# Eight weight residues moved from GpSimd to VectorE, and the order of work at two turns of the second network changed

## What was changed

Three things are edited. The residues of weight tiles 0 to 7 are formed by VectorE, as one instruction of 1,024 columns, in place of two instructions of 512 columns on GpSimd, and tiles 5, 6 and 7 are scaled, rounded and split one step earlier. In rounds 0 and 1 of the second network the four remaining transposes stand one by one between the products, with their additions and copies moved to match; in round 2 product 5 stands ahead of the first `down_c`; the wait for the stored output is left out for the first gated tile. In each batch the last two input residues, and the last rounding, of the next batch are moved to an earlier place.

```diff
-W_STEP = ([14, 18, 24, 25, 26, 28, 29, 30] + [72 + 2 * j for j in range(8)]
+W_STEP = ([14, 18, 24, 25, 26, 27, 28, 29] + [72 + 2 * j for j in range(8)]
@@ TensorE
-            def products_4_3(q):
+            def product_4(q):
+                pe.wait_ge(part_ok, 4 * q + 1)
                 product(q, u_ps[1], A22, T4)
+
+            def product_3(q):
                 pe.wait_ge(part_ok, 4 * q + 2)
                 product(q, u_ps[0], S4, B22)
@@
-            for z in range(QUADS + 2):
+            product_1(0)
+            down(N1 + N2 - 1, (0, 1))
+            products_6_2(0)
+            down(N1 + N2 - 1, (2, 3))
+            product_5(0)
+            product_7(0)
+            extra_transposes(ys[0])
+            product_4(0)
+            product_3(0)
+            extra_transposes(ys[1])
+            product_1(1)
+            products_6_2(1)
+            product_5(1)
+            product_7(1)
+            extra_transposes(ys[2])
+            product_4(1)
+            product_3(1)
+            extra_transposes(ys[3])
+            for z in range(2, QUADS + 2):
                 if z == QUADS + 1:
                     down_globals((0, 1, 2))
                 if z < QUADS:
                     product_1(z)
-                if z == 0:
-                    down(N1 + N2 - 1, (0, 1))
-                if z < QUADS:
                     products_6_2(z)
-                if z == 0:
-                    down(N1 + N2 - 1, (2, 3))
-                if z >= 2:
-                    down_c(z - 2, (0,))
-                if z < QUADS:
+                if z == 2:
                     product_5(z)
-                if z == 1:
-                    extra_transposes(ys[0])
-                    extra_transposes(ys[1])
+                down_c(z - 2, (0,))
+                if 2 < z < QUADS:
+                    product_5(z)
                 if z < QUADS:
                     product_7(z)
-                if z == 1:
-                    extra_transposes(ys[2])
-                    extra_transposes(ys[3])
@@ VectorE
+            def weights_lo(j):
+                dve.wait_ge(whi_ok, j + 1)
+                v.tensor_tensor(w_lo[j][:, :], w_raw[W_SLOT[j]][:, :], w_hi[j][:, :].bitcast(f32),
+                                ALU.subtract).then_inc(wlo_ok, 1)
@@
+                if s - 1 in W_AT and W_AT[s - 1] < HALF:
+                    weights_lo(W_AT[s - 1])
                 if s in W_AT and W_AT[s] < 2 * HALF:
                     scale_up(W_AT[s])
@@
-                prepare[z + 3, 1], prepare[z + 3, 2] = [(x_low, b, 3)], [(x_low, b, 4)]
-                prepare[z + 4, 0], prepare[z + 4, 1] = [(x_low, b, 5)], [(x_low, b, 6)]
+                prepare[z + 3, 1], prepare[z + 3, 2] = [(x_low, b, 3)], [(x_low, b, 4), (x_low, b, 5)]
+                prepare[z + 4, 0] = [(x_low, b, 6)]
@@
+            add_y(ys[0], len(CH2) - 1)
             parts_11_and_u2(0)
-            y_sum(1, 0)
-            add_y(ys[0], len(CH2) - 1)
             add_y(ys[1], len(CH2) - 1)
             part_u3(0)
             parts_22_and_u4(0)
+            y_sum(1, 0)
             parts_12_and_21(0)
@@ ScalarE, high_g of rounds 0 and 1
-                        y_stored(act, TILES - 1)
+                        if q == 1:
+                            y_stored(act, TILES - 1)
@@ ScalarE, rounds z
-                if z == 1:
-                    for use in ys:
-                        extra_high(use)
+                if z < 2:
+                    extra_high(ys[2 * z])
+                if z == 0:
+                    extra_high(ys[1])
                 if 0 < z <= QUADS:
                     sigmoid(z - 1, 0)
+                if z == 1:
+                    extra_high(ys[3])
@@
-                    for i in ((0, 1, 2), (3, 4, 5))[r - 2]:
+                    for i in ((0, 1, 2), (3, 4, 5, 6))[r - 2]:
                         x_high(b, i)
-                if r == 0 and 1 < b <= BATCH:
-                    x_high(b - 1, 6)
@@ GpSimd
+                if j == HALF:
+                    pool.wait_ge(wlo_ok, HALF)
@@
-                if s - 1 in W_AT:
+                if s - 1 in W_AT and W_AT[s - 1] >= HALF:
                     weights_lo(W_AT[s - 1])
```

More of the change, by code:

```diff
@@ L844, in _ @@
                     product_1(z)
-                if z == 0:
-                    down(N1 + N2 - 1, (0, 1))
-                if z < QUADS:
                     products_6_2(z)
-                if z == 0:
-                    down(N1 + N2 - 1, (2, 3))
-                if z >= 2:
-                    down_c(z - 2, (0,))
-                if z < QUADS:
+                if z == 2:
                     product_5(z)
-                if z == 1:
-                    extra_transposes(ys[0])
-                    extra_transposes(ys[1])
+                down_c(z - 2, (0,))
+                if 2 < z < QUADS:
+                    product_5(z)
                 if z < QUADS:
                     product_7(z)
-                if z == 1:
-                    extra_transposes(ys[2])
-                    extra_transposes(ys[3])
-                if z >= 2:
-                    down_c(z - 2, (1, 2))
+                down_c(z - 2, (1, 2))
                 if z < QUADS:
-                    products_4_3(z)
-                if z >= 2:
-                    down_c(z - 2, (3,))
+                    product_4(z)
+                    product_3(z)
+                down_c(z - 2, (3,))
             down_globals((3,))
```

## The program it belongs to

```python
s_g = scale * q_g @ k_all.T;  out_g = softmax(s_g) @ v_all
s_ll = where(|i - j| <= 32, scale * q_l @ k_l.T, -1e9)
out_l = softmax(concat(scale * q_l @ k_g.T, s_ll)) @ concat(v_g, v_l)
x = concat(out_g, out_l), heads joined          # 4 x 576 x 512

xn = (x - mean) / sqrt(var + 1e-6) * g_ln       # first network
y = x + relu(xn @ w_ch1) @ w_ch2                # 512 -> 2048 -> 512

h = relu(y @ w_in)                              # second network, 512 -> 1024
conv = 3 taps along the sequence, one filter for each of the 1024 channels
out = (h * sigmoid(conv)) @ w_out               # 1024 -> 512
```

## Baseline

| | before |
|---|---|
| median of 3 runs | 709.19 us (708.36 to 709.33) |
| the profiled execution | 707.97 us, span 706.2 us |
| PE (TensorE matmul) busy | 674.0 us, 95% |
| DVE (VectorE) busy | 336.9 us, 48% |
| ACT (ScalarE) busy | 283.3 us, 40% |
| POOL (GpSimd) busy | 107.1 us, 15% |
| granted TensorE clock | 0.988 of full speed |
| chain that ended last | PE 75%, DVE 11%, ACT 5%, issue 4%, DMA 2%, POOL 2% |

### One profiled run, no edit

One profiled execution on the slowest core, in us unless ns is written; L12 is line 12 of the kernel. 1 busy time (PEld: TensorE's weight loads), 2 busy tenths in 40 slices (PEclk: granted clock), 3 DMA queues, 4 the chain that ended last, 5 costly groups with the idle time before them and its releaser, 6 DMA issues.

```text
span 706.2 us, 14744 instructions
## 1 busy us (share of the span) xinstructions
PE 674.0 (95%) x6089; PEld 575.5 (82%) x6090; DVE 336.9 (48%) x882; ACT 283.3 (40%) x572; POOL 107.1 (15%) x98
## 2 busy tenths in 40 slices
PE   8779799999999999999999999999979999898997
PEld 4558588878888888999999988888869889797986
DVE  3675435443543343111312221143378798888872
ACT  5556443434343143221212212124265666575652
POOL 0124400000000024312213040513400000000000
PEclk9899999999999999999999999999999999999999
DMA  9999454646531245216144463504310110210102
GB/s 318 381 366 343 159 212 169 218 139 220 169 135 34 90 137 179 90 66 188 38 122 136 138 168 116 167 17 163 124 60 0 65 60 1 78 46 0 60 1 74
DMA packets 65746, 92.68 MB, mean 131 GB/s; under 512 B 6928, under 2 KB 44048, under 8 KB 65168
## 3 DMA queue, kind: packets, MB, share of 16 engines
q1 hardware_dynamic: 65312, 91.22, 38.4%
q10 hardware_dynamic: 368, 0.52, 0.3%
HBM read 66.57 MB, written 25.17 MB: 130 GB/s over the span
## 4 chain that ended last, share of the span: by engine, by line
PE 75%; DVE 11%; ACT 5%; issue 4%; DMA 2%; POOL 2%; SPq 0%; ACTq 0%
PE u_ps L584 31%; PE y_ps L584 23%; PE s_ps L584 11%; PE t_ps L635 4%; PE o_ps L584 4%; DVE cv L1068 2%; DVE cv L1074 2%; POOL w_lo L1429 2%; DMA two<-in_kq 2%; DVE xc L1019 1%; ACT hc L1327 1%; ACT cv L1311 1%; DVE rows L1050 1%; DVE rows L1038 1%; DVE rows L1058 1%
## 5 line engine op out<-in xcount | busy, mean ns | idle before, releaser
L995 DVE SCALAR_TENSOR_TENSOR hb<-u_ps,hb 128x384 fp32r<-128x384 f32 (+1 forms) x48 | 28.9, 602 | 166.8 <-ACT hb L1267 166.8
L1267 ACT ACTIVATE hb<-u_ps 128x384 fp32r<-128x384 f32 (+1 forms) x48 | 25.3, 527 | 169.7 <-PE u_ps L584 169.7
L584 PE MATMUL u_ps<-xn,w_hi 128*128 128x256 f32 x448 | 85.7, 289 | 5.7 <-POOL w_lo L1429 5.6
L584 PEld LDWEIGHTS u_ps<-xn,w_hi 128*128 128x128 f32 x448 | 70.4, 190 | 9.7 <-POOL w_lo L1429 6.7
L584 PE MATMUL u_ps<-xb,w_hi 128*128 128x384 f32 (+1 forms) x256 | 72.2, 363 | 0.0
L995 DVE SCALAR_TENSOR_TENSOR h_lo<-u_ps,h_hi 128x256 fp32r<-128x256 f32 x56 | 23.8, 424 | 94.9 <-ACT h_hi L1267 94.9
L584 PE MATMUL u_ps<-xc,ws_hi 128*128 128x272 f32 x320 | 62.9, 291 | 5.7 <-DVE xc L1019 5.6
L1429 POOL TENSOR_TENSOR w_lo<-w_raw,w_hi 128x512 fp32r<-128x512 f32 x36 | 47.0, 1327 | 117.9 <-ACT w_hi L1242 85.4
L584 PE MATMUL u_ps<-xn,w_lo 128*128 128x256 f32 x224 | 63.2, 282 | 0.0
L584 PE MATMUL y_ps<-w_hi,hb 128*128 128x512 f32 x192 | 60.8, 397 | 0.0
L1068 DVE SCALAR_TENSOR_TENSOR cv<-rows,conv_sb,cv 128x544 f32<-128x544 f32 x64 | 50.0, 783 | 18.1 <-ACT cv L1311 16.9
(11 more groups left out here) (142 smaller groups left out, 1393.2 us busy)
## 6 DMA issues: line engine op xcount, KB each, us to landing
vv<-in_vx SPq DMA_DIRECT2D x16, 1300.0 KB, 9.2
two<-in_kq SPq DMA_DIRECT2D x15, 704.0 KB, 8.1
w_raw<-in_wall SPq DMA_DIRECT2D x18, 512.0 KB, 4.4
xn_parts<-xn SPq DMA_DIRECT2D x14, 512.0 KB, 4.8
xb<-xn_parts SPq DMA_DIRECT2D x14, 512.0 KB, 7.0
y_first<-y_sb SPq DMA_DIRECT2D x17, 256.0 KB, 4.5
yl<-y_first SPq DMA_DIRECT2D x17, 256.0 KB, 4.0
xr<-x_rows SPq DMA_DIRECT2D x17, 256.0 KB, 3.6
```

The source lines that it names most:

```text
L584: return nc.tensor.matmul(out, lhsT, rhs, start=start, stop=stop)
L995: v.scalar_tensor_tensor(out=lo, in0=u_ps[n % 2][:, 0:width], scalar=0.0, in1=hi.bitcast(f32), op0=ALU.max, op1=ALU.subtract).then_inc(hlo ...
L1267: nc.scalar.activation(h_parts(n)[0], u_ps[n % 2][:, 0:width], ACT.Relu).then_inc(hhi_ok, 1)
```

## On the chip

The kernel now needs 1.3% less time.

| | before | after |
|---|---|---|
| median | 709.01 us (708.36 to 709.33, 4 runs) | 699.88 us (698.49 to 700.0, 4 runs) |
| span of the profiled execution | 706.2 us | 696.7 us |

The ratio of after to before is 0.9868, with a 95% interval of 0.9851 to 0.9885: the kernel became faster by 9.1 us.

The account below looks back on a forecast made before the run. TensorE's order of work was taken to set the time, its idle time being what can be won. 4.5 - 0.5 + 3.5 + 3.5 = 11.0 us off 709.2 gives 698.2 us, between 694.5 and 703.5.

Parts of the forecast that it names:

- the three terms of the sum: Gains: start of the feed-forward part 4.5 less 0.5 us, passage into the second network 3.5, batch turns 3.5.
- the discount: Batch turns: of 5.6 us waiting for the last input residue only 3.5 counted, part returning as VectorE's and ScalarE's work.
- The passage into the second network: TensorE's waits of 0.82, 1.13 and 2.89 us before transposes and first gated tile: 3.5 of 4.84 us won.
- The first half of the mechanism: Passage into the second network: first gated tile goes without the last transposed tile's store, which held it; wait 2.89 us.
- The weight residues: Start of feed-forward: 4.5 of 5.6 us waiting for GpSimd's residues expected back, less 0.5 us for tiles among attention heads.
- The strongest way to a slower kernel: VectorE behind ScalarE's rounding delays row maxima, about 1.5 us per tile, eight tiles, turns win nothing: 712 us; slower 0.06.

## Looking back

### Why the prediction was right in size and wrong in its parts

Forecast was 698.2 us (694.5 to 703.5), and 699.88 us was measured, 9.1 us less than before where 11.0 were expected. The direction and the size were right, but the three terms of the sum were not: two were too large (by 3.9 and 1.2 us) and one was too small (by 4.0 us, by the medians). That the sum came out inside the range is the luck of errors that cancelled.

**The main cause is the turn from one batch to the next.** Before, the residue of the last input block stood in VectorE's queue behind two gates and two splits of the round before it, and TensorE, which needs it for the last product of the round, waited 5.6 us in three waits for it. The change moves that residue ahead of the second gate and of both splits, and the rounding that it needs, which had ended only 0.1 us before it, into the round before. With these edits alone the kernel took 701.49 us beside 708.95 us, ratio 0.990 (0.9871 to 0.9929), 7.5 us less (5.0 to 9.1); its list of TensorE's waits has no such wait. ScalarE's half alone, the earlier rounding, left the time where it was (709.06 beside 708.99 us) and the three waits too (6.1 us): the place in VectorE's queue holds the wait by itself. The rounding had to move with it, since the residue can't go ahead of it.

**The failed step at the turns was the discount.** The prediction counted 3.5 of the 5.6 us, since "part of such a wait would come back as VectorE's and ScalarE's added work just before". That did not happen. No work was added, it was only moved, and VectorE took it up without holding TensorE: each turn gave 1.8 to 1.9 us in the profiled executions (5.7 us in all with these edits alone, so the whole wait), and 0.5 us more came in the round behind the last turn, for a reason that was not looked for. What lies between these 6.2 us and the 7.5 us of the medians is within the interval. One cost that the forecast didn't have can be in it. In four of the six profiled kernels that kept the turn waits, one of the waits of about 2.1 us was followed by a granted clock of 0.50 to 0.76 (the level of 1.2 GHz in part of the stretch), and this cost another 1.3 to 1.5 us. In the two that had lost the waits the clock was 1.00 at all three turns; two profiles are few, so that the edits ended these falls is likely and not shown. In the profile of before the turns happened to be free of it, so the page of the profile gave no hint. The Trainium skill, page "TensorE: Matmul & The Clock Gate", Part 1, says that the clock is set by how busy the engine has been recently and that the moment of a change varies from run to run; falls in some of the six and not in others, behind nearly equal gaps, are in line with that.

**The passage into the second network: 3.5 us expected, 2.3 measured.** With the edits of this part alone the kernel took 706.63 us beside 708.95 (ratio 0.9972, 0.9958 to 0.9987). The first half of the mechanism was right: ScalarE rounds the first gated tile at 520.38 us in place of 523.65 (1.1 us of this the kernel after had won before), since it no longer waits for the last transposed tile to be stored, and TensorE's gaps of 0.82, 1.13 and 2.89 us are gone. The failed step was to subtract them as if nothing else could hold TensorE there. The chain of gate, rounding and split through ScalarE and VectorE is the longer one in these rounds. Product 5 of round 2 now stands ahead of the first down product, and needs a copy by ScalarE that stands in its queue behind the two gated tiles: a new wait of 3.29 us for `p_sb`, and 1.25 us for `rows` before it. So 4.54 us of new gaps stand in place of 4.84 us. What is won is that the last gap ends sooner: 18.38 us after the first network's last matmul, and not 19.63 us. Up to round 3 of the second network the new order took 46.0 to 46.1 us, 1.6 us less than the 47.7 us of the old order in four profiled kernels; in the kernel before the old order took 48.4 us, as the clock was at 0.57 for the 6 us behind the gap. Whether the old place of product 5 would win more was not tried.

**The weight residues: 4.0 us expected (4.5 less 0.5), nothing measured.** With this part alone the kernel took 708.86 us beside 708.95 (ratio 0.9999, 0.9981 to 1.0018). The sizes in the forecast held: VectorE needs 1.21 to 1.23 us for one residue, GpSimd needed 2.5 to 2.95, the scaling beside it fell from 1.31 to 0.69 us, and TensorE waits no more for GpSimd. The Trainium skill, page "SBUF — State Buffer", section "SBUF: two separate sides", has GpSimd and VectorE take turns at a pair of ports when VectorE reads two tensors there; the 1.31 and 0.69 us of the scaling agree.

The failed step was to take the three earlier steps for a pure gain, and VectorE's added work for nearly free (0.5 us, for two tiles among the attention heads). VectorE's queue is in the program's order, and in the trace row maxima of the attention stand between the later residues too (at 58.44, 66.57, 75.92 and 84.34 us in the kernel after). What stands ahead of them delays them. With GpSimd's residues and the earlier steps alone, VectorE came to tile 5 before its load had landed and stood still for 5.00 us, where at the old step it had scaled this tile without a wait; the kernel took 708.27 us beside 708.99. With the residues on VectorE this wait is small: 0.66 us in the kernel after, where the load landed 8.26 us after its issue, and none with this part alone. There the residues and scalings that were pulled ahead hold the maxima themselves. With this part alone the maxima of one head stood at 75.15 us where they stood at 73.44 us with the old steps. In the kernel after, ScalarE's exponentials waited 6.7 us for VectorE's row maxima between 56 and 90 us, where they had waited 1.2 us. TensorE pays with new gaps, the largest of them 3.10 us, before a product that must wait for VectorE's `x_loc`.

With the residues on VectorE and the old steps the kernel took 707.01 us beside 708.95 (ratio 0.9974, 0.9959 to 0.9988): 1.9 us were to be had, and the earlier steps threw them away. That it is the steps is shown by these two runs; that they act through the delayed maxima is read from the traces and was not tried by itself. Even there less came back than the wait, so VectorE's added work costs something too; how much was not separated. The old steps were not tried inside the whole change.

The three parts multiply to 0.990 x 0.9972 x 0.9999 = 0.9871, against 0.9868 for the whole: no sign that they feed each other, though with intervals of 0.15 to 0.3% on each part an effect of 1 to 2 us would not be seen. The strongest way to a slower kernel that was named had VectorE held behind ScalarE's rounding for about 1.5 us for each of eight tiles. In the kernel after VectorE waited 1.9 us in all for that rounding between 56 and 90 us, and TensorE's work was delayed by about what it no longer waited for GpSimd.

### What to carry to other kernels

Where one engine works nearly all the time, a short wait that recurs at each turn of the loop is worth its whole length, if the work that ends it can be moved within its own engine's queue past work that nobody waits for; look in the chain for the instruction just ahead of the one that releases. Moving an instruction earlier in a queue that runs in the program's order delays everything that it passes, by its own time and by any wait for its data: read who needs the passed instructions, and when the data lands, before moving the step. Removing a gap is worth only the distance to the next chain that ends there, and product order at such a place should be read against the queue of the engine that copies the product out.

### What was not expected of the hardware

Idle stretches of TensorE of about 2.1 us were followed, in some executions and not in others of nearly the same program, by a lower granted clock: at the third turn in two profiled kernels (0.73 behind 2.07 us idle, 0.58 behind 2.06 us) and at the second turn in two others, while the kernel before and one more passed all three turns, with gaps up to 2.07 us, at 1.00. The cost was 1.3 to 1.5 us each time. The row of the earliest case, with GpSimd's residues at the earlier steps, where a gap of 2.05 us had ended at 603.22 us (busy time in a stretch, columns as above):

```profile
605.00:608.00 3.00, 3.00 (x13) 2.71 (x12) 1.43 (x2) 1.70 (x4) 0.00 (x0) 0.50 0.75 313
```

The longer gap in the passage, 2.89 us, was followed by a granted clock of 0.50 in five of the six profiled kernels that have it. How long it stayed there differed: in the kernel before and one more to about 532 us, which cost some 0.8 us, and in the others for a shorter time, with no loss that shows in the start of round 3. So a gap of 2 to 3 us on this engine can cost more than its length, and the profile of one execution does not tell how much more.
